# Scaling attention probabilities on GpSimd before their transposes, from tile 5 on

## The diff under test

From half tile 10 (`AHEAD`; tile 5) on, VectorE inverts the row sums pair by pair, and GpSimd multiplies the pair's probabilities with them in place, before TensorE transposes them and before the sink columns are gathered. The inverse sums of these half tiles are neither spread nor transposed, and the attention output is copied out of PSUM without a product. Half tiles without sinks have no transpose of their own any more; those with sinks keep the one of the gathered sink probabilities. The low parts of q and k of every first half of a tile move on GpSimd to the next slot, behind the scaling; the load into the buffer that they free moves one slot too.

```diff
+    AHEAD = (PAIRS * TB + 4) // 2
     NHALF = NPAIR // 2
+    half_jobs = [e for e in range(NHALF) if e < AHEAD or has_sinks(e // 2)]
...
-    inverted_in = {2 * e + 2: e for e in range(NHALF)}
+    half_job_in = {2 * e + 3: e for e in half_jobs}
+    inverted_in = {2 * e + 2: e for e in range(AHEAD)}
...
+        def inverted(e):
+
+            return 1 + 2 * (min(e + 1, AHEAD) + 2 * max(e + 1 - AHEAD, 0)) if e >= 0 else 1
...
-                    if a == splits[c - QR][1] + 1:
+                    (T_was, half_was), slot = splits[c - QR]
+                    if a == slot + (1 if half_was or slot == FS else 2):
                         load_qk(c)
...
+            def scale_pair(u):
+                e = u // 2
+                W = P + NS if joined(u // PAIRS) else width(u // PAIRS)
+                scaled[0] += 1
+                pool.wait_ge(norm_step, inverted(e) - 2 * (1 - u % 2))
+                mine = prob[:, 2 * u % PR:2 * u % PR + 2, 0:W]
+                nc.gpsimd.tensor_tensor(mine, mine, row_inv[:, e % 2, 2 * (u % 2):2 * (u % 2) + 2].unsqueeze(2).to_broadcast(
+                    [P, 2, W]), ALU.mult).then_inc(prob_scaled, 1)
...
                 if u in inverted_in:
                     spread_inverse(inverted_in[u])
-                if u in inverted_in:
-                    gather_sinks(inverted_in[u])
+                if 2 * AHEAD < u <= NPAIR:
+                    scale_pair(u - 1)
+                for T, half in split_in(u - 1):
+                    if not half and u - 1 > FS:
+                        low_qk(T, half)
+                if u % 2 == 0 and 0 < u <= NPAIR:
+                    gather_sinks(u // 2 - 1)
                 if u in scaled_in and u != FS - 1:
                     split_x(scaled_in[u])
                 for T, half in split_in(u):
-                    low_qk(T, half)
+                    if half or u == FS:
+                        low_qk(T, half)
...
                 if has_sinks(e // 2):
                     wait(dve, o_done, sunk(e))
                     nc.vector.tensor_copy(psT[:, :], bank_[:, 2 * P:3 * P]).then_inc(sink_step, 1)
+                if e >= AHEAD:
+                    dve.wait_ge(sink_step, sunk(e) + 1)
+                    low = psT[P // 2:P, :]
+                    nc.vector.tensor_tensor(low, bank_[P // 2:P, 2 * P:3 * P], low.bitcast(F32),
+                                            ALU.subtract).then_inc(half_ready, 1)
+                    return
...
+            def invert_pair(u):
+                e, heads = u // 2, slice(2 * (u % 2), 2 * (u % 2) + 2)
+                dve.wait_ge(exp_done, 2 * u + 2)
+                if e < AHEAD + 2:
+                    dve.wait_ge(inv_spread, AHEAD)
+                else:
+                    dve.wait_ge(prob_scaled, u - 4 - 2 * AHEAD + 1)
+                made = inverted(e) - 2 * (1 - u % 2)
+                nc.vector.tensor_reduce(sum_eps[:, heads], row_sum[:, e % 2, heads, :], mybir.AxisListType.X,
+                                        ALU.add).then_inc(norm_step, 1)
+                dve.wait_ge(norm_step, made - 1)
+                nc.vector.reciprocal(row_inv[:, e % 2, heads], sum_eps[:, heads]).then_inc(norm_step, 1)
...
             def scale_half(e):
+                if e >= AHEAD:
+                    wait_out(dve, e)
+                    wait(dve, x_ready, e)
+                    nc.vector.tensor_copy(att[:, :, :], o_bank(e)[:, 0:2 * P].rearrange("p (c n) -> p c n", c=2)).then_inc(
+                        att_ready, 1)
+                    return
...
+                if 2 * AHEAD < a <= NPAIR:
+                    invert_pair(a - 1)
...
             def turn_pair(u):
...
                 pe.wait_ge(exp_done, 2 * u + 2)
+                wait(pe, prob_scaled, u - 2 * AHEAD + 1)
...
             def turn_half(e):
...
-                pe.wait_ge(inv_spread, e + 1)
                 bank_ = t_bank(k)
-                for c in range(2):
-                    src = inv_wide[:, 2 * c:2 * c + 2, :].rearrange("p h d -> p (h d)")
-                    ins = nc.tensor.transpose(bank_[:, c * P:(c + 1) * P], src, ident[:, :])
+                if e < AHEAD:
+                    pe.wait_ge(inv_spread, e + 1)
+                    for c in range(2):
+                        src = inv_wide[:, 2 * c:2 * c + 2, :].rearrange("p h d -> p (h d)")
+                        ins = nc.tensor.transpose(bank_[:, c * P:(c + 1) * P], src, ident[:, :])
```

More of the change, by code:

```diff
@@ L137, in sink_window_attention_two_ffn @@
     for a in range(LAST):
-        if a in turned_in:
-            job["half", turned_in[a]] = len(job)
+        if a in half_job_in:
+            job["half", half_job_in[a]] = len(job)
         if 1 <= a <= NPAIR:
@@ L316, in sink_window_attention_two_ffn @@
         inv_spread = sem("inv_spread")
+        prob_scaled = sem("prob_scaled")
         scale_ready = sem("scale_ready")
@@ L354, in wait_out, with halves @@
                 eng.wait_ge(pv_done, 2 * e + 2)
+        def halves(e):
+            return sum(i < e for i in half_jobs)
+        def inverted(e):
+            return 1 + 2 * (min(e + 1, AHEAD) + 2 * max(e + 1 - AHEAD, 0)) if e >= 0 else 1
         def q_splits(c):
@@ L485, in const @@
                 ins.then_inc(const_step, 1)
-            gathered, x_done, spread = [0], [0], [0]
+            gathered, x_done, spread, scaled = [0], [0], [0], [0]
             def spread_inverse(e):
@@ L515, in low_qk @@
                 wait(pool, inv_spread, spread[0])
+                wait(pool, prob_scaled, scaled[0])
                 wait(pool, k_ready, c)
@@ L531, in gather_sinks @@
                 pool.wait_ge(exp_done, 4 * (e + 1))
+                wait(pool, prob_scaled, 2 * (e + 1 - AHEAD))
                 last = max((s for s in range(e) if has_sinks(s // 2) and s % 2 == e % 2), default=None)
@@ L637, in exp @@
                 if n % 4 == 0:
-                    act.wait_ge(norm_step, 1 + 2 * max(e - 1, 0))
+                    act.wait_ge(norm_step, inverted(e - 2))
                 if u >= PR // 2:
@@ L1039, in _ @@
                         join(2 * a)
-                if a in turned_in:
-                    take_half(turned_in[a])
+                if a in half_job_in:
+                    take_half(half_job_in[a])
                 if a in scaled_in and a != FS - 1:
@@ L1165, in taken @@
                     else:
-                        pe.wait_ge(half_ready, i + 1)
+                        pe.wait_ge(half_ready, halves(i + 1))
             def turn_pair(u):
@@ L1217, in weigh_sinks @@
                 T = e // 2
-                pe.wait_ge(half_ready, e + 1)
+                pe.wait_ge(half_ready, halves(e + 1))
                 if e == 2 * 2:
@@ L1292, in strassen @@
                         pe.wait_ge(pT_dve, n_joined(NPAIR))
-                        pe.wait_ge(half_ready, NHALF)
+                        pe.wait_ge(half_ready, len(half_jobs))
                         pe.wait_ge(s_read, 2 * NPAIR)
@@ L1365, in _ @@
                     hidden(F + 1, 0)
-                if a in turned_in:
-                    turn_half(turned_in[a])
+                if a in half_job_in:
+                    turn_half(half_job_in[a])
                 if not turns(F) and not turned:
```

## The computation

```python
scores = scale * np.matmul(q, k.transpose(0, 1, 3, 2))      # batch 2, 8 heads, seq 768, head_dim 64
keep = is_sink | in_window                                   # 4 sinks, window of 128
scores = np.where(keep, scores, -1000000000.0)
scores = scores - np.max(scores, axis=-1, keepdims=True)
a = np.exp(scores)
a = a / (np.sum(a, axis=-1, keepdims=True) + 1e-09)
x = np.matmul(a, v)                                          # to [1536 tokens, 512]
...
h = x @ w_in;  x = np.maximum(0.01 * h, h) @ w_out           # 512 -> 2048 -> 512
h = x @ w_in2; y = (h / (1.0 + np.exp(-h))) @ w_out2         # 512 -> 2048 -> 512
```

## Where the time went without the edit

| | before |
|---|---|
| median of 3 runs | 611.51 us (611.38 to 611.60) |
| the profiled execution, its time | 611.96 us |
| its span in the profile | 610.2 us |
| TensorE matmul (PE) busy | 603.0 us, 99% |
| VectorE (DVE) busy | 375.2 us, 61% |
| ScalarE (ACT) busy | 304.8 us, 50% |
| GpSimd (POOL) busy | 129.3 us, 21% |
| transposes of the inverse sums (line 1189) | 48 |
| granted clock of TensorE | 1.0 throughout |

### One profiled run, no edit

The page is one execution under the profiler, slowest core; times in us unless marked ns, Lnnn a source line. Parts: engine busy times, 40 slices in busy tenths (PEclk is TensorE's granted clock), DMA queues, the critical chain, the costliest instruction groups (busy, mean ns, idle before and its releaser), DMA issues.

```text
span 610.2 us, 10194 instructions
## 1 busy us (share of the span) xinstructions
PE 603.0 (99%) x3596; PEld 510.4 (84%) x3596; DVE 375.2 (61%) x794; ACT 304.8 (50%) x665; POOL 129.3 (21%) x180
## 2 busy tenths in 40 slices
PE   9999999999999999999999999999999999999997
PEld 5778888888788888888878889999898989899996
DVE  4864764555557677432785476766677675756562
ACT  5875455554435454222454464646555464635442
POOL 5834422233333241150475000000000000000000
PEclk9999999999999999999999999999999999999999
DMA  8624543444123222130786534343435544445301
GB/s 299 191 73 107 155 139 108 141 131 127 37 53 105 87 70 73 66 113 0 237 291 240 177 135 155 121 164 121 152 117 168 177 147 139 141 146 192 119 1 69
DMA packets 26961, 80.58 MB, mean 132 GB/s; under 512 B 3360, under 2 KB 4512, under 8 KB 26912
## 3 DMA queue, kind: packets, MB, share of 16 engines
q1 hardware_dynamic: 26528, 79.88, 40.8%
q10 hardware_dynamic: 384, 0.07, 0.1%
HBM read 71.54 MB, written 8.39 MB: 131 GB/s over the span
## 4 chain that ended last, share of the span: by engine, by line
PE 92%; DVE 4%; issue 1%; ACT 1%; DMA 1%; SPq 0%; DVEq 0%; ACTq 0%
PE y_ps L1327 22%; PE y_ps L1270 20%; PE h_ps L1249 17%; PE s_ps L1278 8%; PE h_ps L1278 8%; PE o_ps L1211 3%; PE t_ps L1278 3%; PE s_ps L1249 3%; PE s_ps L1155 2%; PE t_ps L1179 2%; PE o_ps L1224 1%; PE t_ps L1189 1%; DVE x_sums L953 1%; DVE g L921 1%; PE s_ps L1141 1%
## 5 line engine op out<-in xcount | busy, mean ns | idle before, releaser
L1270 PE MATMUL y_ps<-g,wout 128*128 128x512 f32 x576 | 146.6, 396 | 0.6 <-DVE g L921 0.6
L1327 PE MATMUL y_ps<-wout,g 128*128 128x512 f32 x576 | 139.6, 391 | 0.0
L1327 PEld LDWEIGHTS y_ps<-wout,g 128*128 128x128 f32 x576 | 104.8, 188 | 20.3 <-issue 0.4
L1270 PEld LDWEIGHTS y_ps<-g,wout 128*128 128x128 f32 x576 | 103.9, 188 | 20.5 <-issue 1.7
L1249 PE MATMUL h_ps<-x,win 128*128 128x512 f32 x480 | 120.7, 395 | 0.0
L1249 PEld LDWEIGHTS h_ps<-x,win 128*128 128x128 f32 x480 | 87.0, 188 | 16.3
L916 DVE TENSOR_TENSOR wout<-w_raw,wout 128x512 fp32r<-128x512 f32 x82 | 58.3, 711 | 44.5 <-ACT wout L681 44.5
L642 ACT ACTIVATE prob<-sm,neg_max 128x260 f32<-128x260 f32 (+2 forms) x96 | 42.8, 446 | 78.7 <-DVE sm L850 56.5
L744 ACT ACTIVATE g_f<-c_sum 128x512 f32<-128x512 f32 x24 | 15.2, 633 | 83.4 <-DVE c_sum L974 83.4
L921 DVE TENSOR_TENSOR g<-g_f,g 128x512 fp32r<-128x512 f32 x48 | 35.4, 737 | 33.1 <-ACT g L689 33.0
L844 DVE CUSTOM_DVE_ANT_0 sm<-s_ps,mask 128x260 f32<-128x260 f32 (+1 forms) x67 | 27.2, 406 | 42.8 <-PE s_ps L1155 37.7
(11 more groups left out here) (145 smaller groups left out, 964.3 us busy)
## 6 DMA issues: line engine op xcount, KB each, us to landing
w_sums<-w_sums SPq DMA_DIRECT2D x32, 640.0 KB, 3.9
w_raw<-w SPq DMA_DIRECT2D x36, 512.0 KB, 3.4
w_raw<-w SPq DMA_DIRECT2D x48, 384.0 KB, 3.1
qk_raw<-qk SPq DMA_DIRECT2D x28, 260.0 KB, 4.2
stage<-w SPq DMA_DIRECT2D x8, 512.0 KB, 5.6
v<-vt SPq DMA_DIRECT2D x12, 256.0 KB, 5.0
y<-qk_raw SPq DMA_DIRECT2D x12, 256.0 KB, 3.0
qk_plain<-qk_first SPq DMA_DIRECT2D x4, 520.0 KB, 4.4
```

The lines of the kernel that those rows point to most:

```text
L1270: ins = mm(y_ps[d][:, :], wout[:, split_slot[split_of[F]], wp, d * P:(d + 1) * P], g[:, gp, F % 2, :], start=(first and wp == HI and gp == ...
L1327: ins = mm(y_ps[d][:, :], g2[:, q % 2, gp, at, d % 2 * P:(d % 2 + 1) * P], wout[:, slot, wp, :], start=(first and wp == HI and gp == HI), ...
```

## Expected

TensorE was taken to bound the kernel, so a change is worth what it takes out of TensorE's stream: 14 x 0.3 = 4.2 us, no new wait, 611.5 - 4.2 = 607.3 us, range 605.6 to 609.6.

## Measured

Faster: a run takes 0.50% less time than it did.

The changed kernel took 608.79 us (median of 5 runs, 608.35 to 610.24) against 611.51 us (611.33 to 612.01) for the kernel before in the same comparison: 2.72 us less, a ratio of 0.9950 with a 95% interval of 0.9937 to 0.9963. The time lies within the stated range, 1.5 us above the predicted 607.3.

A forecast was written before the change was run, and what follows sets the result against it.

The forecast's parts named there:

- What bounds the kernel: TensorE bounds the kernel: busy 603.0 of 610.2 us, clock at full speed, hardly any wait on another engine during attention.
- The size of a pair of transposes: On TensorE, removing the two inverse-sum transposes saves a half tile about 0.3 us, or 0.34 without the switching cost.
- Every half tile the same: Each of the 14 half tiles from the eleventh on saves TensorE 0.3 us, 4.2 us in all.
- The added sum, reciprocal and product cost TensorE no wait: At 28 later pairs, this VectorE and GpSimd chain takes an estimated 2 us, leaving around 2 us before TensorE's transposes.
- The moved low parts: First half's q and k behind a product: 3.65 us of GpSimd in TensorE's 6 to 8 us slot, in time.
- GpSimd and VectorE slow each other: Low parts come late; TensorE waits some 1.2 us at each of the last six tiles: 614.5 us; chance of slower 0.06.

## Looking back

### Why the prediction was right, and where it was too large

The change scales the probabilities of the later tiles on GpSimd ahead of their transposes, and so takes two transposes of the inverse row sums out of TensorE's stream in each of 14 half tiles (four of the eight heads of 128 rows). The prediction, 607.3 us with a range of 605.6 to 609.6, priced these transposes and expected no new wait; 608.79 us was measured.

**What bounds the kernel: right.** TensorE is busy for 99% of the span before (603.0 of 610.2 us) and after (599.6 of 606.6 us), and, apart from the first 10 us of the program, time moved only where its stream or its waits moved.

**Main cause of the 2.72 us: the removed transposes.** Taken out of the kernel before with nothing added, they brought 2.46 us (609.37 against 611.83 us). In the traces a half tile gives 0.21 to 0.25 us at 11 places, with the whole change and with the removal alone. Put back as idle work into the changed kernel, the transposes made it take 613.77 us, about 4.7 us more than the changed one; that is more than they are worth, because at three half tiles new waits and the transposes together took 3.0 us, while at ten others the step was the same 0.21 to 0.25 us.

**The size of a pair of transposes: the step that was too large.** The prediction said that a half tile saves about 0.3 us, from the distance of two starts of weight loads, 0.34 us, less a cost of switching. That distance holds some 0.12 us by which the first load ran ahead under the matmuls before it. The prediction had a better price beside it: the single sink transpose took 0.11 us to the next load, and twice that is 0.22 us. The starts of the matmuls, 173.16 and 173.38 us, give 0.22 us, and 14 x 0.22 = 3.0 us in place of 4.2; 611.5 - 3.0 = 608.5 us, 0.3 us from the median. That the sum comes so near is in part luck, since one half tile gave nothing and two gave double.

**Every half tile the same: wrong at three of them.** At one (157 us) TensorE then waited 0.51 us, not 0.29, for a bank of PSUM that VectorE still read, and nothing was won. At two (near 202 and 231 us) the change won 0.42 us and not 0.21. There the kernel before lost about 0.2 us to a wait for VectorE's copy of the transposed pair, and the changed kernel did not. With the transposes taken out of the kernel before and nothing added, nothing was won at these two. With the products left out of the changed kernel, the waits were back at both (0.5 us of TensorE in two waits). So the 0.8 us at these two needed the removal and an earlier copy on VectorE together; the prediction held what VectorE and GpSimd do to be off the path.

**The added sum, reciprocal and product cost TensorE no wait: right.** The prediction left about 2 us; in the trace the products ended 1.06 to 4.7 us ahead of the transposes of their pair. With the products left out the kernel took 609.90 us against 611.91 us, no better than with them. A product took 0.63 us at 20 of the 28 pairs and 1.05 us at the widest four.

**The moved low parts: right that they come in time, but their move was needed.** GpSimd's low parts of q and k (what rounding left) stand one slot later, behind a product. Alone in the kernel before, the move left the time as it was (611.68 against 611.91 us). Without it the changed kernel took 613.76 us against 611.83 us: at the place where the feed-forward layer goes to its next block of rows, a product stood behind the low parts, TensorE sat idle for 2.83 us, and its granted clock was 0.53 and 0.61 in the next two windows of 2 us, which cost a further 1.6 us. The prediction did not ask what the old order would have cost.

**GpSimd and VectorE slow each other: the mechanism is real, but in the changed kernel TensorE did not wait for it.** It was the way in which the forecast could have failed. With the transposes put back, a subtraction of VectorE that began 0.01 us behind GpSimd's took 1.86 us in place of 0.80, and at three places TensorE waited 1.7 us in all for what came after such an overlap. Each time it had begun one slot earlier: the 0.21 us by which TensorE was later moved a minimum of VectorE from 0.2 us ahead of GpSimd's low part of k to 0.02 or 0.03 us behind it, and the minimum took 1.43 to 1.46 us in place of 0.29. The Trainium skill, "SBUF — State Buffer", section "Who interferes with whom", says that an operation of VectorE with two inputs in SBUF, against one of GpSimd that reads SBUF, does not share: the second to issue is blocked until the first ends. The traces agree: a minimum that takes 0.29 us alone took 0.54, 1.04 or 1.33 us, and ended 0.14 to 0.16 us behind GpSimd's operation each time. GpSimd can be the second too: in the changed kernel its low part of k, begun at 159.08 us, 0.01 us behind a subtraction of VectorE, took 1.84 us in place of 1.32.

**What stays open.** The trace accounts for 3.2 us within attention, the medians for 2.7 us with an interval of 2.3 to 3.9. The start of the program moves by tenths to over 2 us from run to run. The profiled execution of the kernel before had a wait of 0.6 us near 316 us, for a VectorE subtraction that took 1.79 us beside GpSimd; no other trace has this wait, not even that of the kernel before with only the low parts moved. How often it comes in other runs of the kernel before was not measured. The 0.42 us at the two half tiles are told from one trace of each kernel, and what the lighter VectorE adds to them beside the products was not tested apart.

### What to carry to other kernels

Price work on TensorE by the starts of matmuls, not of weight loads, wherever the kind or size of the matmul changes: a load runs ahead under what stands before it. On a kernel bound by one engine, moving work off it pays what that work occupied there, if the idle engine's new chain ends before the bound engine arrives; look at the slot with the least room, such as the one where the order of the stream changes, because one wait there, with the lower clock behind it, cost 4.4 us, more than all 14 savings brought. Where VectorE and GpSimd both work from SBUF, compare their start times too: 0.2 us of shift in another engine's stream can cost or save an overlap of a microsecond.

### What had not been expected

The start differs between executions, and not by waits alone. Below are weight loads of the filler matmuls of 512 columns (matmuls at the start whose result nobody uses), in the changed kernel and then in the changed kernel with the transposes put back as idle work (timeline):

```profile
4.80 1.41 PEld L1176 LDWEIGHTS y_ps<-filler 128*128 128x128 bf16 x8
```

```profile
6.26 0.15 PEld L1179 LDWEIGHTS y_ps<-filler 128*128 128x128 bf16 x1 [0.28 <-issue]
6.69 0.15 PEld L1179 LDWEIGHTS y_ps<-filler 128*128 128x128 bf16 x1 [0.27 <-issue]
7.12 0.15 PEld L1179 LDWEIGHTS y_ps<-filler 128*128 128x128 bf16 x1 [0.28 <-issue]
```

They are about 0.21 us apart in the first and 0.43 us in the second, though the granted clock reads 1.00 in both. The second profile came from an execution of 615.93 us, 2.2 us above its median, and TensorE's stream is 2.4 us behind at the first transposes. The profiles of the kernel without the products and of the move alone show the 0.43 us too; the other four, that of the kernel before among them, show 0.21 us. The Trainium skill, "TensorE: Matmul & The Clock Gate", section "Wait — 56ns, not 53.3ns?", gives 426.7 and 215.7 ns from start to start of matmuls of 512 columns at 1.2 and 2.4 GHz. The spacing fits its two levels, but the granted clock in the profile does not show the lower one; that the clock was low there is an inference from the spacing.

The other surprise is the sign of the overlap: adding 28 products (0.69 us on average) to GpSimd took no time, and leaving them out again brought back two waits. With the products the low part of k starts 0.20 us behind VectorE's minimum, which takes 0.29 us; without them it starts 0.26 us ahead of it, and the minimum takes 1.22 us.
